# Three-stage kernel on one core: transfers of the transform in another order, a rounding ahead of the first high part in two quads, and one operand sum per tile

**Profiler page.** One profiled execution on the slowest core, in us unless ns is written; L12 is line 12 of the kernel. 1 busy time (PEld: TensorE's weight loads), 2 busy tenths in 40 slices (PEclk: granted clock), 3 DMA queues, 4 the chain that ended last, 5 costly groups with the idle time before them and its releaser, 6 DMA issues.

```text
span 960.4 us, 14476 instructions
## 1 busy us (share of the span) xinstructions
PE 947.0 (99%) x4182; PEld 779.1 (81%) x4182; DVE 748.4 (78%) x1156; ACT 597.1 (62%) x1074; POOL 652.6 (68%) x528
## 2 busy tenths in 40 slices
PE   8999999999999999999999999999999999999998
PEld 6877888888888888778788888888888888888886
DVE  7789988888888988999666766676676667667665
ACT  5655454555455455454677777777767767767665
POOL 2219779888888889788476666756666665765542
PEclk9999999999999999999999999999999999999999
DMA  9931111111211210302800100110020011001001
GB/s 374 354 66 51 34 44 44 72 54 44 83 43 44 91 67 22 125 22 79 314 2 0 65 23 1 44 44 1 1 86 1 1 43 44 1 1 44 1 0 44
DMA packets 24119, 59.26 MB, mean 62 GB/s; under 512 B 7802, under 2 KB 14594, under 8 KB 23298
## 3 DMA queue, kind: packets, MB, share of 16 engines
q1 hardware_dynamic: 22484, 51.10, 14.9%
q0 software_dynamic: 1584, 7.55, 2.1%
HBM read 38.40 MB, written 20.24 MB: 61 GB/s over the span
## 4 chain that ended last, share of the span: by engine, by line
PE 55%; DVE 1%; ACT 0%; issue 0%; DVEq 0%; ACTq 0%
PE bank L1205 24%; PE bank L1223 9%; PE bank L1225 9%; PE bank L1224 9%; PE bank L1146 2%; PE bank L1181 1%; PE bank L1180 1%; PE bank L1179 1%; DVE gv L957 0%; DVE rem L949 0%; ACT sn L674 0%; ACT gh L682 0%; ACT rnd L667 0%; DVE val L894 0%; DVE xr L867 0%
## 5 line engine op out<-in xcount | busy, mean ns | idle before, releaser
L429 POOL TENSOR_TENSOR gl<-gv,gh 128x502 fp32r<-128x502 f32 x189 | 241.3, 1288 | 184.6 <-ACT gh L682 184.6
L411 POOL TENSOR_TENSOR al<-act_,ah 128x502 fp32r<-128x502 f32 x144 | 191.2, 1349 | 4.8 <-ACT ah L594 4.7
L682 ACT ACTIVATE gh<-gv 128x502 fp32r<-128x502 f32 x192 | 118.4, 617 | 84.7 <-DVE gv L957 84.5
L957 DVE TENSOR_TENSOR gv<-sn,bank 128x502 f32<-128x502 f32 x192 | 129.8, 676 | 51.9 <-ACT sn L674 50.3
L949 DVE SCALAR_TENSOR_TENSOR rem<-rnd,bank 128x502 f32<-128x502 int32 x192 | 125.3, 673 | 55.0 <-ACT rnd L667 54.8
L406 POOL TENSOR_TENSOR act_<-gate,val 128x502 f32<-128x502 f32 x72 | 115.2, 1600 | 61.9 <-DVE val L894 57.6
L594 ACT ACTIVATE ah<-act_ 128x502 fp32r<-128x502 f32 x144 | 89.5, 625 | 103.6 <-PE bank L1181 49.8
L674 ACT ACTIVATE sn<-rem 128x502 f32<-128x502 f32 x192 | 119.0, 620 | 53.1 <-DVE rem L949 53.0
L1223 PE MATMUL bank<-gh,wo 128*128 128x502 f32 x384 | 150.3, 391 | 1.1 <-DVE gl L961 1.0
L1225 PE MATMUL bank<-gh,wo 128*128 128x502 f32 x384 | 149.7, 390 | 0.0
L1224 PE MATMUL bank<-gl,wo 128*128 128x502 f32 x384 | 149.5, 389 | 0.0
(11 more groups left out here) (146 smaller groups left out, 1747.2 us busy)
## 6 DMA issues: line engine op xcount, KB each, us to landing
xin<-xq SPq DMA_DIRECT2D x6, 1032.0 KB, 7.5
x_d<-xr SPq DMA_DIRECT2D x6, 1004.0 KB, 3.8
xr<-x_d SPq DMA_DIRECT2D x6, 1004.0 KB, 4.8
out<-yo SPq DMA_DIRECT2D x10, 502.0 KB, 2.8
tev<-tev_d POOLq DMA_DIRECT2D x6, 756.0 KB, 7.9
wo_d<-wot SPq DMA_DIRECT2D x8, 512.0 KB, 2.6
wo<-wo_d SPq DMA_DIRECT2D x8, 512.0 KB, 6.2
w_d<-w2t SPq DMA_DIRECT2D x4, 896.0 KB, 4.6
```

What stands on the lines that cost most here:

```text
L411: nc.gpsimd.tensor_tensor(al[:, f % 2, s, :], act_[:, s, :], ah[:, f % 2, s, :].bitcast(F32), ALU.subtract).then_inc(a_lo, 1)
L429: nc.gpsimd.tensor_tensor(gl[:, e, :], gv[:, e, :], gh[:, e, :].bitcast(F32), ALU.subtract).then_inc(g_lo, 1)
L957: nc.vector.tensor_tensor(gv[:, e, :], sn[:, e % 2, :], bank_of(q, (C11, C12, C22, CHAIN)[e]), ALU.mult).then_inc(gvs, 1)
```

**Starting point.**

- median of three runs: 962.25 us (961.33 to 962.58)
- the profiled execution's own time: 962.2 us
- its span: 960.4 us
- PE busy: 947.0 us
- DVE, POOL, ACT busy: 748.4, 652.6, 597.1 us
- granted PE clock, mean: 1.000

**Computes.**

```python
X = np.fft.fft(x, axis=1); X = np.fft.fft(X, axis=2)      # x: 2 x 3008 x 256
x = X.real.astype(np.float32).reshape(6016, 256)
gate = 1 / (1 + np.exp(-(x @ w_gate))); val = x @ w_val   # 256 -> 1536
x = (gate * val) @ w_out                                  # 1536 -> 256
h = x @ w_in                                              # 256 -> 2048
return ((h * np.cos(h)) @ w_out2).astype(np.float32)      # 2048 -> 256
```

**Patch.** Seven edits.

1. The table `dtab` comes in one part, not two, with half the bytes, by SP's queue right behind `load_w(0)` and no longer by POOL's. ACT copies its high part into `dhl`, DVE subtracts for the low part; both stand behind `split_w(0)` and ahead of `split_w(1)` or `fold_rows(0)`. PE waits for DVE's subtraction (`d_lo`) in place of the transfer.
2. 14 matmuls on zeros, not 16.
3. SP loads x5 ahead of the first piece of the output weights, and x5 waits for `tev` number 3 where it waited for number 4.
4. POOL issues `tev` 0 without a wait for x3, and `tev` 3 waits for the landing of `tev` 0 where it waited for x4.
5. DVE does `odd_x_lo(4)` and `even_x_lo(4)` ahead of `fold_rows(5)`.
6. The four sums of the last chunk of stage B come one per tile, in tiles 3 to 6.
7. In the first and the last quad of stage C ACT does `round_of(g, q, 1)` ahead of `back_hi(g, 0)`. In the first, the evacuation moves behind `round_of(2)` on ACT and behind `remainder(1)` on DVE. In the last, DVE does `remainder(3)` ahead of `value(2)`, and `value(3)` ahead of `back_lo(2)`; ACT does `sine(3)` ahead of `back_hi(2)`. DVE's last chunk is written out, where a loop ran over it.

```diff
-WARM = 16
+WARM = 14
...
+    draw = put("draw", R + 28464, [HALVES * CW])
...
         load_w(0)
+        sp.dma_start(draw[:, :], dtab).then_inc(d_in, 16)
         load_x(0)
...
         load_x(4)
+        sp.wait_ge(ev_in[M], 16)
+        load_x(5)
         sp.wait_ge(w_done, 2 * WCH)
+        sp.wait_ge(ev_in[M + 1], 16)
         load_o1(0)
-        sp.wait_ge(ev_in[M + 1], 16)
-        load_x(5)
...
-        pool.dma_start(dhl[:, :, :, :].rearrange("p l h n -> p (l h n)"), dtab).then_inc(d_in, 16)
         pool.dma_start(ident[:, :], ident_in).then_inc(id_in, 16)
...
-        pool.wait_ge(x_in[1], 32)
         for i in range(2 * M):
+            if i == 1:
+                pool.wait_ge(x_in[1], 32)
             if i == M:
                 pool.wait_ge(w_lo, 4)
-                pool.wait_ge(x_in[0], 48)
+                pool.wait_ge(ev_in[0], 16)
...
         split_w(0)
+        act.wait_ge(d_in, 16)
+        nc.scalar.activation(dhl[:, 0, :, :].rearrange("p h n -> p (h n)"), draw[:, :], ACT.Copy).then_inc(d_hi, 1)
         split_w(1)
...
+            edge = new or g == G2 - 1
+            if not edge:
+                back_hi(g, 0)
             round_of(g, q, 1)
+            if edge:
+                back_hi(g, 0)
+            round_of(g, q, 2)
             if new:
                 evac_b(PCH - 1)
-            round_of(g, q, 2)
...
+        sine(G2 - 1, 3)
         back_hi(G2 - 1, 2)
-        sine(G2 - 1, 3)
         back_hi(G2 - 1, 3)
...
         split_w(0)
+        dve.wait_ge(d_hi, 1)
+        nc.vector.tensor_tensor(dhl[:, 1, :, :].rearrange("p h n -> p (h n)"), draw[:, :], dhl[:, 0, :, :].rearrange("p h n -> p (h n)").bitcast(F32), ALU.subtract).then_inc(d_lo, 1)
         fold_rows(0)
...
-            if last and f in (1, 2):
-                combine_x(f - 1)
+            if last and 3 <= f < 7:
+                combine_x(f - 3)
...
+            remainder(g, q, 1)
             if new:
                 evac_b(PCH - 1)
-            remainder(g, q, 1)
             remainder(g, q, 2)
...
             value(g, q, 1)
+            if after:
+                remainder(g, q, 3)
             value(g, q, 2)
```

More of the change, by code:

```diff
@@ L154, in build @@
     odd_in, ev_in = [sem(f"odd_in{m}") for m in range(M)], [sem(f"ev_in{i}") for i in range(2 * M)]
-    zeros, blank, w_hi, w_lo = sem("zeros"), sem("blank"), sem("w_hi"), sem("w_lo")
+    zeros, blank, d_hi, d_lo, w_hi, w_lo = sem("zeros"), sem("blank"), sem("d_hi"), sem("d_lo"), sem("w_hi"), sem("w_lo")
     w_done, w_rest, wt_hi, wt_lo = (sem(n) for n in ("w_done", "w_rest", "wt_hi", "wt_lo"))
@@ L710, in quad @@
             sine(g, 0)
-            back_hi(g, 0)
+            edge = new or g == G2 - 1
+            if not edge:
+                back_hi(g, 0)
             round_of(g, q, 1)
+            if edge:
+                back_hi(g, 0)
+            round_of(g, q, 2)
             if new:
                 evac_b(PCH - 1)
-            round_of(g, q, 2)
             if not first and q == 0:
@@ L841, in _ @@
         fold_quarter(4)
-        fold_rows(5)
         odd_x_lo(4)
         even_x_lo(4)
+        fold_rows(5)
         fold_cols(5)
@@ L921, in combine_x @@
         def combine_x(part):
+            j = (0, 2, 1, 3)[part]
+            a, b = ((xr0[:, 3, :], xr0[:, 0, :]), (xr0[:, 2, :], tq0[:, 0, :]), (xr0[:, 2, :], xr0[:, 3, :]), (xr0[:, 1, :], tq0[:, 1, :]))[j]
             if part == 0:
                 dve.wait_ge(x_back, 16)
[L924 to L930, removed]
+            elif part >= 2:
+                dve.wait_ge(t_sum, 2 * part - 3)
+            nc.vector.tensor_tensor(tq0[:, j, :], a, b, ALU.subtract).then_inc(t_sum, 1)
         def split_lo(j):
@@ L967, in evac_c, with quad @@
             nc.vector.tensor_scalar(yo[:, s, 1, :], YC[s][1][:, 0:NC], TWO_PI, None, ALU.mult).then_inc(y2_d, 1)
-        def quad(p, q, first):
+        def quad(p, q, first, after=False):
             g = p * QN + q
@@ L1004, in _ @@
             quad(1, q, False)
-        with dve.Fori(2, PCH) as p:
+        with dve.Fori(2, PCH - 1) as p:
             for q in range(QN):
                 quad(p, q, False)
+        for q in range(QN):
+            quad(PCH - 1, q, False, q == QN - 1)
         dve.wait_ge(g_lo, 4 * G2 - 3)
         back_lo(G2 - 1, 1)
-        remainder(G2 - 1, QN - 1, 3)
+        value(G2 - 1, QN - 1, 3)
         back_lo(G2 - 1, 2)
-        value(G2 - 1, QN - 1, 3)
         back_lo(G2 - 1, 3)
@@ L1108, in _ @@
             nc.tensor.matmul(banks[7][:, :], zero[:, 0:P], zero[:, :], start=True, stop=True)
-        pe.wait_ge(d_in, 16)
+        pe.wait_ge(d_lo, 1)
         turn(0)
@@ L1335 @@
     dtab = np.concatenate([np.cos(turn), np.sin(turn)[:, 1:], (-1.0) ** l - 1], axis=1).astype(np.float32)
-    dtab = np.ascontiguousarray(two(dtab).reshape(HALVES, P, 2, CW).transpose(1, 2, 0, 3)).reshape(P, 2 * HALVES * CW)
+    dtab = np.ascontiguousarray(dtab.reshape(HALVES, P, CW).transpose(1, 0, 2)).reshape(P, HALVES * CW)
     nc = bacc.Bacc("TRN2", target_bir_lowering=False, num_devices=1, dynamic_dma_scratch_size=1024)
```

**Forecast.** TensorE was taken as the bound, busy 947.0 of 960.4 us, so only its stops could be won. Terms +0.1 - 2.7 - 1.6 - 0.75 - 1.2 = -6.15 took 962.2 to 956.0 us, range 955.2 to 958.4.

**Outcome.** The kernel needs nearly the same time, 0.42% less.

| | before | after |
|---|---|---|
| median | 962.22 us (961.33 to 963.45, 6 runs) | 958.56 us (956.56 to 959.49, 6 runs) |
| ratio | | 0.9958, 95% interval 0.9944 to 0.9971 |
| profiled execution | 962.2 us, span 960.4 | 959.49 us, span 957.7 |
| mean granted PE clock of that one | 1.000 | 0.996 |

The change gains 3.7 us where 6.15 were forecast. The time stands at the upper end of the range, 958.4: the median is 0.2 us above it, and the ratio times 962.2 gives 958.2. Its six runs fall into groups by the granted clock: 956.56 and 956.80 at 1.000; 958.47, 958.64 and 958.88 at 0.998; 959.49 at 0.996. The profile is that of the slowest, 959.49, so the losses read from it are larger than those of the median.

The account below looks back on a forecast made before the run.

Parts of the forecast that it names:

- rivals A to C: Stage B contention, 957.1, chance 0.13; x5 or start late, 957.8, 0.10; the two quads gain half, 957.0, 0.13.
- Stage A: Edits 3 to 5 remove PE's stops for `xol` of x4 and `xe` of x5: -2.7 us, bounds -1.5 to -2.9.
- The sums: Last chunk of stage B, edit 6: one sum per tile removes PE's stops, -1.6 us, bounds -0.3 to -1.76.
- Rival A: Last chunk of stage B: DVE and GpSimd contention keeps PE's stop, term -0.5, total 957.1 us; chance 0.13.
- The quads: Stage C, edit 7: shorter PE stops, -0.75 us in the first quad and -1.2 in the last.
- Written-out code of DVE: DVE's last chunk written out costs nothing while DVE idles in every quad; some tenths if its code came late.
- the table and the start: Kernel start, edits 1 and 2: x0 folded slightly later, +0.1 us, bounds -0.4 to +0.6.
- part of the 512 KB of the old table ran beside x0 and is gone: Kernel start: this offsets the 0.64 us of the 256 KB now ahead of x0, so x0's delay was taken as +0.15.
- wins nothing: it waits the longer: Kernel start: PE can start `turn(0)` 1.6 us earlier but gains nothing, waiting longer at `turn(1)`.
- Rival D: PE's 2.5 us pause ahead of `turn(1)` halves its clock; some 990 us if it lasted to 50.84; chance 0.03.
- That two matmuls on zeros are gone costs nothing: Kernel start, edit 2: 14 matmuls on zeros instead of 16 were priced at no cost, with or without the later `turn(1)`.
- B. x5 is not early enough, or the start is later: Stage A's second stop returns, +1.2 us, and the start is later, +0.5: total 957.8 us; chance 0.10.

Follow-up runs that it names:

- f: The kernel before with edits 3 to 5 alone: 959.62 us, ratio 0.9969.
- g: The kernel before with edit 6 alone: 960.58 us, ratio 0.9983.
- h: The kernel before with edit 7 alone: 960.42 us, ratio 0.9978.
- a: The change without edits 1 and 2 (table in two parts on GpSimd's queue, 16 matmuls on zeros): 956.14 us, ratio 0.9938 to the kernel before.
- i: The change without edits 1 and 2, and with DVE's `split_w(1)` ahead of `fold_half(0)`: 958.21 us, ratio 0.9955 to the kernel before.
- k: The change without edit 1, so the old table with 14 matmuls on zeros, not 16: 957.12 us, ratio 0.9945 to the kernel before.
- c: The change with ten more matmuls on zeros between `turn(0)` and `turn(1)`: 957.11 us, ratio 0.9949 to the kernel before.
- b: The kernel before with edits 1 and 2 alone: 963.60 us, ratio 1.0018.
- j: c with the transfer of `ident` moved behind the landing of x0: 958.99 us, ratio 0.9972 to the kernel before.
- d: The change with the half table on GpSimd's queue, no longer ahead of x0: 957.74 us, ratio 0.9957 to the kernel before.

**Why the prediction was right or wrong.**

Right: the kernel is faster. That the time falls at the end of the range and not far outside it is luck: its upper part was drawn for rivals A to C, and none of them happened as described. Right in size, by the profile and by single runs of the edits:

- *Stage A*, forecast -2.7: both stops gone, f gives -2.5, in its own trace 2.6. The price was read from one profile, in which the stop for `xol` was 1.28; g and h show 0.37 and 0.46 for it, so the agreement to 0.2 us is in part luck. x5 was in the buffer before DVE came to it at 48.35, though everything ran 3.5 us later than I had reckoned; the table of waits has no `stage`, `tev` or `todd`. `xe` of x5 ran at 55.66, behind the output weights' low part, and PE did not stop for it.
- *The sums*, forecast -1.6: g gives -1.6. The exclusive lock of which the Trainium skill tells (SBUF — State Buffer, engine ports) fits the sums, all four took 1.75 us. Rival A, built on it, was still wrong: the lag reached 1.9 us of the 2.0 reckoned, under the 2.7 that are free. (From the prediction's own rows a sum of 1.76 in 1.11 us of idleness would have given 0.65 a tile and 2.6 in all, not 2.0; under 2.7 it is by either.)
- *The quads*, forecast -1.95: h gives -1.7, by the stops 0.7 and 1.19, in sum 1.9.
- *Written-out code of DVE*: no cost seen.

Wrong: **the table and the start**. I put it at +0.1 with +0.6 as the worst, and it is +2.4 (958.56 - 956.14). Two steps of it failed.

1. *"part of the 512 KB of the old table ran beside x0 and is gone"*. From before I had only the landing of both. Seven profiles with the old order fold x0 between 7.30 and 7.71 (before, a, f, g, h, i, k), three with the new one at 8.38, 8.62 and 9.31 (c, b, the change). `ident` landed at about 10.6, after x0, and lands at about 9.0 now, so that it runs beside x0; with it out of the way x0 is folded at 7.89 (j). In 4 to 8 us the rate was 311 GB/s in the change where it had been 412, but 380 in c and 407 in b: a low rate made the change's profile the worst and does not explain the other two. The worst case I gave covers only the 256 KB. In c and a, with the clock at full speed in both, this is worth 1.0 us.
2. *"wins nothing: it waits the longer"*. A longer wait is not free for PE. Rival D had the mechanism, the place and the direction, but was priced only as a fall that lasts to 50 us and was given 0.03. The pause was 3.92 us and not the 2.5 reckoned, since x0 was late. In the profile the fall lasted until about 20, four of the six runs show a clock under 1.000, and by c it is worth 958.56 - 957.11 = 1.45 us. The Trainium skill has the gate follow how busy PE was (TensorE: Matmul & The Clock Gate, part 1), and the traces agree: 0.50 from 13 to 16 us behind the pause, 1.00 with the pause filled (c).

*"That two matmuls on zeros are gone costs nothing"* is the same fault, and k shows it: 1.0 us when it stands alone, on a. In the change the two costs above already make up the 2.4.

The +2.4 hold for a kernel without the stops for `xol` and `xe`. In the kernel before, the same edits cost 1.4 (b), because the stop for `xol` shrank.

"B. x5 is not early enough, or the start is later" had the second half of what happened, with 0.6 for it. Its 957.8 lies near the measured time by luck, since it adds 1.2 for a stop that did not come back. The signs I had named did their work: "if the clock row shows less than full speed", and `turn(1)` outside of 12.6 to 13.2.

**What to carry to other kernels.**

A pause of PE at the start of a kernel has two prices, its length and the clock behind it; so filling such a wait with matmuls on zeros can be worth more than starting sooner the work ahead of it, and taking such matmuls away needs a measurement. A transfer put ahead of a critical one delays it, here by 0.7 to 1.8 us where its bytes at the full rate would have taken 0.64; look for what else is moved beside it. A stop further on can absorb a later start (b), so what an edit costs depends on which stops the other edits leave. Where PE is never idle between the places, stops that are removed one by one add up, and each can be priced by its printed idle time plus a fixed rest, 0.28 us here.

**What was not expected of the hardware.**

- The clock fell behind a pause of 1.78 us (k) and one of 2.06 (d), both behind 14 matmuls on zeros, and during the pause of 3.9 us of the change. It did not behind pauses of 1.87 (i) and 2.00 (g) behind 16, nor behind the stop of 1.28 at 50 us of the kernel before. It was back at 1.00 by 14 us in k and by 20 us in the change. What besides the pause decides was not settled. The pause ahead of `turn(0)` is not set by the number of matmuls on zeros alone either: 16 of them took 6.69 us in a and 5.58 in i, 14 took 6.22 in b and 5.29 in c, and each kernel has one profile.
- The time scatters less with edits 3 to 5: f 0.2 us over six runs and a 0.2 over five, against 2.1 for the kernel before over its six and some 2 to 3 for g and h, which lack them. Part of what scatters is the landing of x5 and the stop for `xol` that hangs on it: 1.28, 0.46 and 0.37 us in the profiles of before, h and g. Not all of it: k has edits 3 to 5 and scatters by 2.3 us, j by 4.5, and the stop of 1.03 in stage C of k's profile shows another source, a late load.
- With the same transfers ahead of it, the 1 MB of x0 was ready for its fold at 8.38, 8.62 and 9.31 us in three profiles.
